# An attention and mixture-of-experts kernel on Trainium2: two tiles of expert 0 move ahead of the last batch's routing

## The diff under test

Two tiles of expert 0, from the fixed rows 0 to 127 and 128 to 255 of its area, no longer wait for the tables. Their rows are read by SyncE when three batches have been scattered. PE turns tile 0's rows within the attention loop at j = 82 (into bank 6) and runs up(0) behind it; the rank of batch 3 stands behind up(0); then come turn_rows(1), turn_h(0), up(1), down(0), and only then the wait for a table. The 44 matmuls are gone. If expert 0 has fewer than 256 rows after three batches, `unseen` holds the lack (as a negative number or zero), and the tables count that many rows more for expert 0, so that its third tile starts at the first row that the early tiles have not seen.

The tables come in three parts, with a semaphore each: `row_table` (the x rows), `tile_tables` (the rest of what a tile needs), `route_done` (the streams). DVE's work for tiles 0 to 2 stands between them. The gate logits of seven heads are summed one head earlier (`sum_seven`, in every batch), and the eighth is added by a tensor_tensor. GpSimd takes expert 0's first chunk before the splits of pair 15 and the other three behind the scatter of batch 2, and loads two chunks of expert 1 ahead of the last scatter, two when tile 2's rows have landed. One more block of zeros is written (rows 128 to 255 of expert 0).

```diff
+EARLY = 2
+TILES = N // P + E1 - 1 + EARLY
...
+        TURN_EARLY = DUOS + 2
...
+        def x_bank(i):
+            return 6 if isinstance(i, int) and i == 0 else 4
+
+        def x_buffer(i):
+            return 1 if isinstance(i, int) and i == 1 else 0
...
+                    sp.dma_start(xs_dram[P:2 * P, :], zeros[:]).then_inc(zeroed, 16)
+
+                if n == NP - 1:
+                    load_raw(2)
...
+            sp.wait_ge(scattered, 16 * QT * (B - 1))
+            for i in range(EARLY):
+                sp.dma_start(xr_sb[:, i, :], xs_dram[i * P:(i + 1) * P, 0:D]).then_inc(early_in[i], 16)
+                sp.dma_start(ys_dram[i * P:(i + 1) * P, D:XW], xs_dram[i * P:(i + 1) * P, D:XW]).then_inc(early_aux, 16)
             load_raw(3)
+            load_raws(2)
+            load_raws(3)
...
+                if b == B - 1:
+                    for i in range(EARLY):
+                        pool.wait_ge(early_in[i], 16)
+                    pool.wait_ge(early_aux, 16 * EARLY)
...
+                if n == NP - 1:
+                    pool.wait_ge(qk_hi, n * 4)
+                    split(0, 0, 0, TOP1_ORDER[0])
                 split_qk(n, n % 2)
...
-            pool.wait_ge(qk_hi, NP * 4)
-            split(0, 0, 0, TOP1_ORDER[0])
+            scatter(B - 2)
             split(0, 0, 1, TOP1_ORDER[1])
-            scatter(B - 2)
             pool.wait_ge(scores_ready, DUOS - QT)
             split(0, 0, 2, TOP1_ORDER[2])
             pool.wait_ge(scores_ready, DUOS)
             split(0, 0, 3, TOP1_ORDER[3])
+            pool.wait_ge(logits_summed, B)
+            for i in range(2):
+                load_hi(1, 1, i, TOP1_ORDER[i])
             scatter(B - 1)
-            pool.wait_ge(xrows_in, 16 * 2)
-            for i in range(CHUNKS):
+            pool.wait_ge(xrows_in, 16)
+            for i in range(2, CHUNKS):
                 load_hi(1, 1, i, TOP1_ORDER[i])
...
+            relu_low(0)
+            x_high(1)
+            h_high(0)
+            relu_low(1)
+            act.wait_ge(row_table, 1)
+            act.wait_ge(scattered, 16 * RT)
+            load_rows(EARLY)
+            act.wait_ge(tile_tables, 1)
+            total = tiles_total(act)
+            xt_high(EARLY, True)
+            move_aux(EARLY)
+            h_high(1)
+            store_y(0)
+            with act.Fori(EARLY, total - 2) as i:
...
+            def sum_seven(h):
+                dve.wait_ge(heads_normed, 2 + h + 1)
+                link(v.tensor_reduce(part_l[:], lg_sb[:, 0:H - 1].rearrange("p h t e -> p t e h"), AX.X, ALU.add))
...
-                v.tensor_reduce(logits[:], lg_sb[:].rearrange("p h t e -> p t e h"),
-                                AX.X, ALU.add).then_inc(logits_summed, 1)
+                v.tensor_tensor(logits[:], part_l[:], lg_sb[:, H - 1], ALU.add).then_inc(logits_summed, 1)
...
+                if b == B - 2:
+                    link(v.tensor_scalar(unseen[:], cum_in[0:1, 0:1, 0], -float(EARLY * P), 0.0, ALU.add, ALU.min))
...
+                if j == TURN_EARLY + 1:
+                    xt_low(0)
...
+            relu_high(0)
             read_ranks(last)
             count(last)
             add_ranks(last)
             put(last)
-
-            cnt_, til_, end_, cend_, cst_, rest_, some, upto, next_, ends = (t8[:, i, :] for i in range(10))
+            xt_low(1)
+            h_low(0)
...
+            link(v.tensor_tensor(fill_[:, 0:1], cnt_[:, 0:1], unseen[:], ALU.subtract))
...
+            v.scalar_tensor_tensor(out=tab_r[:], in0=tt[:, 3, :], scalar=float(CAP), in1=tt[:, 0, :],
+                                   op0=ALU.mult, op1=ALU.add).then_inc(row_table, 1)
+            relu_high(1)
...
+            v.tensor_scalar(tab_x[:], end_[:, E1 - 1:E1], -float(N // P), None, ALU.add).then_inc(tile_tables, 1)
+            xt_low(EARLY)
+            copy_y(0)
+            h_low(1)
...
-            dve.wait_ge(route_done, 1)
+            dve.wait_ge(tile_tables, 1)
...
-            rank(B - 1)
-
-            pe.wait_ge(hi_in[0], 16)
-            for k in range(WARM):
-                mm(ps[:, 0, :], Wh[0][:, 0, 0:P], Wh[0][:, 0, 0:512], start=True, stop=True)
...
+                if j == TURN_EARLY:
+                    turn_rows(0)
...
-            turn_rows(0)
+            pe.wait_ge(scores_masked, STEPS + 2 * BANKS)
             up(0)
-            pe.wait_ge(route_done, 1)
-            total = tiles_total(pe)
+            rank(B - 1)
+            pe.wait_ge(heads_normed, 2 + HEADS)
             turn_rows(1)
             turn_h(0)
-            with pe.Fori(1, total - 1) as i:
+            up(1)
+            down(0)
+            pe.wait_ge(tile_tables, 1)
+            total = tiles_total(pe)
+            turn_rows(EARLY)
+            turn_h(1)
+            with pe.Fori(EARLY, total - 1) as i:
                 tile(i, True)
             tile(total - 1, False)
             turn_y([0, 1])

```

More of the change, by code:

```diff
@@ L235, in build @@
         placed = sem("placed")
+        row_table = sem("row_table")
+        early_in = [sem(f"early_in{i}") for i in range(EARLY)]
+        early_aux = sem("early_aux")
+        tile_tables = sem("tile_tables")
         route_done = sem("route_done")
@@ L451, in scatter @@
                                          x_sb[0:n, r, :], None).then_inc(scattered, 16)
-            for n in range(1, NP):
-                split_qk(n, n % 2)
-                if n in HI_AFTER:
-                    i = HI_AFTER[n]
-                    g.dma_start(Wh[0][:, TOP1_ORDER[i], :], weights[:, i * CHUNK:(i + 1) * CHUNK]).then_inc(hi_in[i], 16)
-                if n in SCATTER_AFTER:
-                    scatter(SCATTER_AFTER[n])
             def load_hi(slot, e, i, c):
@@ L631, in xt_high, with relu_low, h_high, tile @@
                 a.copy(xh_sb[:].rearrange("p c t -> p (c t)"), ps[:, 4, :]).then_inc(xt_hi, 1)
-            def tile(i, first, x_next, load):
+            def relu_low(i):
                 act.wait_ge(h_ready, i * 2 + 2)
                 a.activation(h_sb[:, 0:512], ps[:, 0, :], ACT.Relu).then_inc(relu_a, 1)
+            def h_high(i):
+                for k in range(2):
+                    act.wait_ge(ht_turned, i * 2 + (k + 1))
+                    a.copy(hh_sb[:, 4 * k:4 * k + 4, :].rearrange("p c t -> p (c t)"), ps[:, 2 + k, :]).then_inc(ht_hi, 1)
+            def tile(i, x_next, load):
+                relu_low(i)
                 if x_next:
@@ L644, in tile @@
                     move_aux(i + 1)
-                for k in range(2):
-                    act.wait_ge(ht_turned, i * 2 + (k + 1))
-                    a.copy(hh_sb[:, 4 * k:4 * k + 4, :].rearrange("p c t -> p (c t)"), ps[:, 2 + k, :]).then_inc(ht_hi, 1)
-                if not first:
-                    store_y(i - 1)
+                h_high(i)
+                store_y(i - 1)
             def store_y(i):
@@ L886, in _ @@
             put(last)
-            cnt_, til_, end_, cend_, cst_, rest_, some, upto, next_, ends = (t8[:, i, :] for i in range(10))
+            xt_low(1)
+            h_low(0)
+            cnt_, til_, end_, cend_, cst_, rest_, some, upto, next_, ends, fill_ = (t8[:, i, :] for i in range(11))
             e_row, i_row = iota8[0:1, :], iota_t[0:1, :]
@@ L1119, in rank, with turn_rows @@
                 mm(ps[:, 7, RANKS_AT + n:RANKS_AT + 2 * n], ones[:], oh, start=True, stop=True).then_inc(ranks_done, 1)
+            def turn_rows(i):
+                if isinstance(i, int) and i < EARLY:
+                    pe.wait_ge(early_in[i], 16)
+                else:
+                    pe.wait_ge(xrows_in, (i + (1 - EARLY)) * 16)
+                for c in range(DC):
+                    last = turn(ps[:, x_bank(i), c * P:(c + 1) * P], xr_sb[:, x_buffer(i), c * P:(c + 1) * P], ident[:])
+                last.then_inc(xt_turned, 1)
             for k in range(WARM_FIRST):
```

146 lines of the change are left out of this document (73 added, 73 removed).

## The computation

```python
# attention: q, k, v of shape (4, 8, 576, 64), causal window of 128
scores = scale * q @ k^T + slopes * -(i - j), masked outside the window
attn = softmax(scores) @ v                       # -> x of shape (2304, 512)
# top-1 mixture: 8 experts, w1 (512, 1024), w2 (1024, 512)
logits = x @ w_gate; expert_idx = argmax(logits, axis=1)
for e in range(8):
    out[mask_e] = gate_w[mask_e, None] * (relu(x[mask_e] @ w1[e]) @ w2[e])
# dense mixture of 4 experts on that output
out += p[:, e:e + 1] * (relu(x @ w1[e]) @ w2[e])
```

## The kernel as it stood

| what | us |
|---|---|
| median of 3 runs | 1309.67 (1308.75 to 1312.39) |
| the profiled execution | 1309.32 |
| its span, first to last instruction | 1307.7 |
| attention ends (last matmul of L1095) | 193.67 |
| tile 0's first matmul | 215.14 |
| tile 2's first matmul | 243.22 |
| the dense stage starts | about 486.7 |

### Profiler output for the unedited kernel

One profiled execution on the slowest core, in us unless ns is written; L12 is line 12 of the kernel. 1 busy time (PEld: TensorE's weight loads), 2 busy tenths in 40 slices (PEclk: granted clock), 3 DMA queues, 4 the chain that ended last, 5 costly groups with the idle time before them and its releaser, 6 DMA issues.

```text
span 1307.7 us, 20772 instructions
## 1 busy us (share of the span) xinstructions
PE 1268.2 (97%) x6778; PEld 1119.6 (86%) x6779; DVE 572.2 (44%) x1274; ACT 254.1 (19%) x556; POOL 366.8 (28%) x189
## 2 busy tenths in 40 slices
PE   7999987999999989999999999999999999999997
PEld 6888866788888879999999999999999999999996
DVE  7778775222222225443443443343434444343433
ACT  3656540111111113111111111111111111111110
POOL 4465682756657550003003003002002001100013
PEclk8999988999999999999999999999999999999998
DMA  7566634888888782003003002002102101000012
GB/s 273 178 247 254 270 125 164 316 286 317 297 298 305 277 311 74 1 1 129 1 1 126 3 1 101 29 1 92 36 0 68 60 0 65 1 0 1 1 49 97
DMA packets 36799, 158.54 MB, mean 121 GB/s; under 512 B 7184, under 2 KB 7312, under 8 KB 22416
## 3 DMA queue, kind: packets, MB, share of 16 engines
q1 hardware_dynamic: 15264, 82.15, 17.3%
q0 software_dynamic: 9824, 59.85, 12.4%
q10 hardware_dynamic: 11664, 15.89, 3.8%
HBM read 140.73 MB, written 17.23 MB: 121 GB/s over the span
## 4 chain that ended last, share of the span: by engine, by line
PE 92%; DVE 2%; DMA 2%; POOL 1%; issue 1%; ACT 0%; ACTq 0%; POOLq 0%; DVEq 0%
PE ps L1241 31%; PE ps L1254 31%; PE ps L1188 9%; PE ps L1174 8%; PE ps L1095 5%; PE ps L1078 2%; DMA x_rows<-x_by_expert 1%; PE ps L1066 1%; PE ps L1199 1%; PE ps L1067 1%; PE ps L1109 1%; PE ps L1151 1%; DVE qk_split L715 1%; PE ps L1217 1%; POOL x_by_expert L450 1%
## 5 line engine op out<-in xcount | busy, mean ns | idle before, releaser
L1241 PE MATMUL ps<-x_t_hi,w_split 128*128 (+1 forms) x1536 | 392.4, 336 | 2.8 <-issue 2.8
L1254 PE MATMUL ps<-w_split,h_t_hi 128*128 128x512 f32 x1152 | 360.5, 394 | 0.0
L1241 PEld LDWEIGHTS ps<-x_t_hi,w_split 128*128 128x128 f32 x1536 | 280.0, 188 | 11.2 <-issue 3.0
L1013 DVE SCALAR_TENSOR_TENSOR out_sums<-ps,share_token,out_sums 128x512 f32 (+1 forms) x270 | 202.7, 751 | 169.7 <-PE ps L1254 169.7
L1241 PE MATMUL ps<-x_t_lo,w_split 128*128 (+1 forms) x768 | 258.4, 336 | 0.0
L1254 PEld LDWEIGHTS ps<-w_split,h_t_hi 128*128 128x128 f32 x1152 | 215.5, 189 | 42.2
L469 POOL TENSOR_TENSOR w_split<-w_raw,w_split 128x2048 fp32r<-128x2048 f32 x48 | 220.2, 4600 | 97.7 <-DMA w_split<-weights 79.7
L999 DVE SCALAR_TENSOR_TENSOR h_t_lo<-ps,h_t_hi 128x384 fp32r<-128x384 f32 x192 | 107.2, 558 | 301.1 <-ACT h_t_hi L681 301.1
L681 ACT ACTIVATE h_t_hi<-ps 128x384 fp32r<-128x384 f32 x192 | 94.2, 491 | 700.0 <-PE ps L1241 700.0
L1254 PE MATMUL ps<-w_split,h_t_lo 128*128 128x512 f32 x576 | 227.5, 395 | 0.0
L463 POOL DMA_DIRECT2D w_split<-weights x20 | 10.8, 545 | 577.8 <-PE ps L1254 553.0
(11 more groups left out here) (153 smaller groups left out, 1005.6 us busy)
## 6 DMA issues: line engine op xcount, KB each, us to landing
w_split<-weights POOLq DMA_DIRECT2D x48, 1024.0 KB, 7.8
w_raw<-weights SPq DMA_DIRECT2D x48, 1024.0 KB, 5.1
qk_raw<-q_k_turned SPq DMA_DIRECT2D x16, 1152.0 KB, 6.3
v_one<-v_ones SPq DMA_DIRECT2D x16, 365.0 KB, 3.4
x_rows<-x_by_expert ACTq DMA_DIRECT2D x21, 256.0 KB, 5.4
y_sorted<-y ACTq DMA_DIRECT2D x21, 256.0 KB, 5.0
y_rows<-y_sorted ACTq DMA_DIRECT2D x18, 260.0 KB, 3.0
v_t<-v_turned SPq DMA_DIRECT2D x16, 288.0 KB, 6.6
```

The lines of the kernel that those rows point to most:

```text
L1013: v.scalar_tensor_tensor(out=a_, in0=ps[:, 2 + k, :], scalar=p_, in1=a_, op0=ALU.mult, op1=ALU.add).then_inc(acc_done, 1)
L1241: last = mm(ps[:, f, 0:GROUP], wt[:, q // 2, at:at + P], xt[:, c, x], start=(k == 0), stop=(k == 3 * DC - 1))
L1254: last = mm(ps[:, 2 + t, :], ht[:, par, f, t * P:(t + 1) * P], wt[:, 2 + q // 2, at:at + D], start=(k == 0), stop=(k == n - 1))
```

## Expected

PE, busy 97% of the span, was taken to bound the kernel. up(3) 17.4 us sooner less 12.3 for one more tile gave 5.1, so 1309.7 - 5.1 = 1304.6 us; range 1296 to 1310.

## Measured

Faster: a run takes 0.51% less time than it did.

| | before | after |
|---|---|---|
| median of 12 runs | 1310.05 (1308.39 to 1312.39) | 1302.74 (1300.23 to 1307.12) |
| the profiled execution, its span | 1309.32, 1307.7 | 1302.80, 1301.2 |
| mean granted clock of the profiled execution | 0.985 | 0.989 |
| attention ends (last matmul) | 193.67 | 193.49 |
| up(2), up(3) | 243.22, 255.48 | 223.41, 237.97 |

The changed kernel takes 0.9949 of the time before, 95% interval 0.9936 to 0.9962: 6.7 us less (7.3 between the two medians), where 5.1 were forecast. In the trace up(3) comes 17.5 us sooner, where the prediction had 17.4. But the two numbers agree because its terms missed in both directions, and that is what this part is about.

What follows compares the result with a forecast made beforehand.

Steps and rivals of the forecast that it cites:

- the net of the seam: Routing to early tiles: up(3) from 255.48 to 235.6, of which 2.5 taken back by the clock, 17.4 us gained.
- 22 tiles, +12.3 us: Expert stage: expert 0 takes 4 tiles instead of 3, adding 12.3 us on PE with nothing to hide it.
- Attention, net 4.2 us: Attention: moved splits free DVE of 7.6 us, one blocked tensor_scalar loses 3.4; attention ends 4.2 us sooner, at 189.4.
- up(0) at 189.6: Start of the first early tile behind attention, whose end was put at 189.4; the prediction does not itself state 189.6.
- wrong altogether: Sign at attention's end: if up(0) does not start before 192, the early tiles overlap nothing and the prediction fails.
- The reduce of seven heads, 0: DVE in attention: one short instruction more in each of four batches, at most 0.8 us in all, taken as 0.
- Routing of batch 3: Last batch's routing on DVE: almost no gain, places known at 200.8 instead of 201.66.
- Handover to up(2), 217.9: Seam: tile 2's rows land at 212.2, tile_tables at 213.6, PE in down(0) to 214.6, so up(2) starts at 217.9.
- rival 2: Last scatter late behind two 1 MB loads in GpSimd's queue: rows 4.2 us later at the median, 1309; chance 0.12.
- The third part, 5.4 us: Tables' third part on DVE blocked by GpSimd's splits of expert 1 until 233.3; up(3) at 235.6, 5.4 us lost.
- Rival 1: Third part of the tables slips through the gaps between splits: up(3) at 230.2 to 232, 1297 to 1300; chance 0.28.
- Clock, 2.5 us before up(3): Seam: after PE's idling for the blocked third part, 2.5 us added for a lowered granted clock.

Runs made afterwards that it cites:

- both loads behind: Changed kernel with all of expert 1's weight traffic, GpSimd's loads and SyncE's raw chunks, waiting until tile 3's rows have landed: 1300.57 us, 0.9908 of before.
- the last kernel: Changed kernel with experts 0 and 7 renamed (21 tiles), identity matmuls in PE's waits, third part of the tables ahead of xt_low(2): 1287.46 us, 0.9828 of before.
- filled waits: Changed kernel with identity matmuls, results never read, in PE's waits to hold the clock: 1305.65 us, 0.9958 of before.
- the repeat: The changed kernel run once more, code unchanged, beside other variants on the same chip: 1301.91 us, 0.993 of before.

## Review

### Why the prediction was right, point by point

The time (1304.6 forecast, 1302.74 measured) and the side were right, and so was the net of the seam. The two big terms of the change, one tile more and work moved under the routing, hold. That the seam's net came out within 0.1 us is luck: two terms of over 5 us were wrong and cancelled. Of its steps:

- **22 tiles, +12.3 us.** Right; 352 matmuls, pace 12.27, and 11.2 us back when the tile goes.
- **Attention, net 4.2 us.** DVE did what was forecast: the two long rows went, a 128x5 tensor_scalar stood 3.52 us where 3.4 were forecast. With the old split order the rows came back. But PE did not follow by 4.2: its idle time in 160 to 194 us fell by 1.7, and the other 2.1 us of that stretch were clock, which the sum had left out there. The end (189.4 forecast, 193.49) was wrong. The step that failed is "attention ends at 189.4": it let PE follow DVE in full, and took the granted clock of the rest of attention as given, where two falls took 3.4 us. Where they stayed away, attention ended at 191.09 and 191.39 (both loads behind, and the last kernel), 2.6 and 2.3 us sooner than before.
- **up(0) at 189.6.** It started at 193.94. The prediction called itself wrong altogether if up(0) did not start before 192. That sign was set too tight: places were known only at 203.3, so up(0) still ran beside the routing.
- **The reduce of seven heads, 0.** Right as far as shown: with both loads behind and the clock at 1.00 no lag is left at head 24, with filled waits 0.5 us.
- **Routing of batch 3.** Places known at 203.3 instead of 200.8; it follows the attention's late end, part of it hidden. The tensor_scalar L888 stood again, 4.09 us, where I had put a two-input instruction: same split, same size. In the repeat it was a two-input one, L872 with 4.59.
- **Handover to up(2), 217.9.** It was 223.41. The failed term is the scatter: 2.6 us taken from the quiet DMA of before, 8.2 measured up to ACT's issue. Of the 5.6 more, 4.6 are the transfer and 1.0 is ACT reading the row from the table, which the prediction had nowhere. I had this as rival 2, with 0.12, 4.2 us of delay and the wrong reason (the queue); the pressed DMA, share 1.0 instead of 0.13, was seen but priced only from a median. It should have been the forecast.
- **The third part, 5.4 us.** It cost nothing in the changed kernel, but a wait of 1.96 us, and 1.25 behind it, in the kernel with filled waits. The forecast took the gap between the splits as 0.8; it was 1.84, and 1.20 where the wait appeared. Rival 1 had 0.28 and named just this. So rivals 1 and 2 came together, not one instead of the other. Busy DMA may be behind both, since the gap ends when a raw chunk lands; but the gap was 2.10 us in the repeat, where the scatter was quicker, so a common cause is not shown.
- **Clock, 2.5 us before up(3).** 2.3 were lost in up(2) itself, behind the wait for the rows; size right, place wrong.

The sum, from up(2) on: 223.41 instead of 217.9, +5.5 (places known 2.5 us late and a scatter 5.6 us longer are 8.1, of which the prediction's own slack behind down(0) hides 2.4). Then 5.4 less for the third part and 0.2 less for the clock. Two errors of some 5 us cancelled.

The Trainium skill (page SBUF — State Buffer, section Who interferes with whom) has tensor_scalar and cast among what can be caught, when their operands meet conditions; the rows agree, down to a 1x8 tensor_scalar of 4.35 us. Its statement that on this chip a tensor_reduce never contends agrees too: in none of the traces did one of the 29 up to 240 us take over 0.8 us.

### What to carry to other kernels

Add up waits and granted clock separately over the same stretches of both traces before an edit is judged by where a stage ends: an edit can have its full gain and the clock take it. Price a small transfer that others wait for by how busy DMA will be then, not by its time in the quiet kernel, and ask whose weights come late when it is given way. Where two errors may share a cause (here busy DMA), give a chance to their coming together.

### What the runs showed of the hardware

- Waits of 1.2 to 1.7 us could take PE's clock to its lower level, and the same wait at the same place did not in another execution: at 98 to 102 us it was 0.57 in the changed kernel, its repeat and two more, 0.50 in one, and 1.00 in before and the five others whose wait was not filled. The Trainium skill (page TensorE: Matmul & The Clock Gate, Part 1) says that the point where the clock rises at the start of a kernel varies from run to run. These rows show as much for its fall behind a wait, which the page's sentence does not speak of.
- The mean granted clock of a whole run tells part of it. Over 16 runs of before it was 0.9846 at a mean span of 1308.9 us, over six of the changed kernel beside them 0.9905 at 1300.8, and over the first 12 of the changed kernel 0.9880 at 1301.8. Within these 12 the shorter ones had the higher clock (correlation -0.92). But this mean counts idle time as well, where a low clock costs nothing. In the two profiled executions, added up in windows of 2 us, PE lost 13.0 and 11.1 us of busy time to the clock and idled 39.5 and 32.2 us, and the rest, its work at full clock, grew by 2.7 us. So of the 6.5 us between them 7.3 are idle time and 1.9 clock, less 2.7 of work: the tile more, less the 44 empty matmuls.
- The last indirect scatter took 2.8 us to release ACT with DMA at a share of 0.2 to 0.6, and 7.2 with it at 0.9 to 1.1, but 4.6 in the repeat at 0.8 to 1.1; a read of 256 KB took 2.5 to 2.8 us, and 8.3 and 9.8 beside the postponed loads.
- Beside GpSimd splits of 4.6 us a DVE operation on 64 numbers took 4.68 us and one on 8 numbers 4.35 us. Where two splits ran back to back (173.85 to 182.85 in the kernel with the old order), the instruction that stood got through between them: L907 ended at 173.90 + 4.52 = 178.42.
